# Loads of the second product's streamed weights moved from SyncE's queue to GpSimd's

### Which function is being tuned?

```python
def _moe2_ref(x, w_gate, w1, w2):          # 2304 tokens, D 512, 8 experts, F 1024
    logits = x @ w_gate
    ...                                    # P: 8 rounds of row and column scaling
    out = np.zeros((N, D), dtype=np.float32)
    for e in range(E):
        h = np.maximum(x @ w1[e], 0.0)     # first product
        ye = h @ w2[e]                     # second product
        out += P[:, e:e + 1] * ye
    return out.astype(np.float32)
```

### What was edited?

`load_stages` and its waits move from SyncE's program to GpSimd's, which until now only makes constants. GpSimd then walks through the 32 passes by itself, its first loads free to go as soon as the last `stages_out` store has landed. The loads, their order within a pass, sizes, buffers and semaphores are the same.

```diff
@@ SyncE
-            def load_stages(n, group):
-
-                if n == 0:
-                    sp.wait_ge(turn_out, 16 * ALL_PAIRS)
-                    if group in (0, 3):
-                        sp.wait_ge(combined, 2 * SUMS)
-                else:
-                    sp.wait_ge(stage_done, taken_no(n - 1, max(STAGE_LOADS[group]), 2))
-                if n < HALVES:
-                    for k in (2 * n, 2 * n + 1):
-                        sp.wait_ge(pair_dn_out[k % PAIRS], 16 * (k // PAIRS + 1))
-                at = STAGE_PLACE.index(STAGE_LOADS[group][0])
-                sp.dma_start(...).then_inc(stage_loaded[group], 16)
...
-                if 2 <= step < 2 + len(STAGE_LOADS):
-                    load_stages(0, (1, 2, 0, 3)[step - 2])
                 if step == 6:
                     store_first()
                 n, j = divmod(step - STAGE_LAG, PRODUCTS)
-                for group in range(len(STAGE_LOADS)):
-                    if 0 <= n < 2 * HALVES - 1 and j == max(STAGE_LOADS[group]):
-                        load_stages(n + 1, group)
@@ GpSimd
+            def load_stages(n, group):
+
+                if n == 0:
+                    pool.wait_ge(turn_out, 16 * ALL_PAIRS)
+                    if group in (0, 3):
+                        pool.wait_ge(combined, 2 * SUMS)
+                else:
+                    pool.wait_ge(stage_done, taken_no(n - 1, max(STAGE_LOADS[group]), 2))
+                if n < HALVES:
+                    for k in (2 * n, 2 * n + 1):
+                        pool.wait_ge(pair_dn_out[k % PAIRS], 16 * (k // PAIRS + 1))
+                at = STAGE_PLACE.index(STAGE_LOADS[group][0])
+                pool.dma_start(...).then_inc(stage_loaded[group], 16)
+
+            for group in (1, 2, 0, 3):
+                load_stages(0, group)
+            for n in range(1, 2 * HALVES):
+                for group in sorted(range(len(STAGE_LOADS)), key=lambda x: max(STAGE_LOADS[x])):
+                    load_stages(n, group)
```

More of the change, by code:

```diff
@@ L403, in load_block @@
                                  block_loaded[group], 16)
-            def load_stages(n, group):
-                if n == 0:
-                    sp.wait_ge(turn_out, 16 * ALL_PAIRS)
-                    if group in (0, 3):
-                        sp.wait_ge(combined, 2 * SUMS)
-                else:
-                    sp.wait_ge(stage_done, taken_no(n - 1, max(STAGE_LOADS[group]), 2))
-                if n < HALVES:
-                    for k in (2 * n, 2 * n + 1):
-                        sp.wait_ge(pair_dn_out[k % PAIRS], 16 * (k // PAIRS + 1))
-                at = STAGE_PLACE.index(STAGE_LOADS[group][0])
-                sp.dma_start(w_stages[group][:, :, :, :, :].rearrange("p r j x n -> p r (j x n)").bitcast(F32),
-                             stages_out[n % HALVES, :, :, at:at + len(STAGE_LOADS[group])].rearrange(
-                                 "p r j n -> p r (j n)")).then_inc(stage_loaded[group], 16)
             def put_out(kk, step):
@@ L569, in _ @@
                                     base=0, pattern=[[-1, P]], channel_multiplier=1).then_inc(const_made, 1)
+            def load_stages(n, group):
[9 more added lines that the diff above has]
+                at = STAGE_PLACE.index(STAGE_LOADS[group][0])
+                pool.dma_start(w_stages[group][:, :, :, :, :].rearrange("p r j x n -> p r (j x n)").bitcast(F32),
+                             stages_out[n % HALVES, :, :, at:at + len(STAGE_LOADS[group])].rearrange(
+                                 "p r j n -> p r (j n)")).then_inc(stage_loaded[group], 16)
+            for group in (1, 2, 0, 3):
[3 more added lines that the diff above has]
+                    load_stages(n, group)
         def dense_tiles(eng, tile):
```

### Where does the old version spend its time?

One profiled execution on the slowest core, in us unless ns is written; L12 is line 12 of the kernel. 1 busy time (PEld: TensorE's weight loads), 2 busy tenths in 40 slices (PEclk: granted clock), 3 DMA queues, 4 the chain that ended last, 5 costly groups with the idle time before them and its releaser, 6 DMA issues.

```text
span 1971.1 us, 34177 instructions
## 1 busy us (share of the span) xinstructions
PE 1934.1 (98%) x12829; PEld 1855.1 (94%) x12829; DVE 1401.3 (71%) x2733; ACT 801.6 (41%) x1520; POOL 0.8 (0%) x7
## 2 busy tenths in 40 slices
PE   6999999999999999999999999999999999999999
PEld 6999999999788888888889999999999999999999
DVE  5555454456688877877767777777777777777777
ACT  4433343344444444444434344344344344344342
POOL 0000000000000000000000000000000000000000
PEclk8999999999999999999999999999999999999999
DMA  5212120046777777878798777777789777777775
GB/s 182 64 50 66 38 86 1 33 160 238 281 293 292 288 304 305 308 303 312 302 379 281 254 245 250 251 246 251 252 301 333 254 242 252 254 243 250 254 242 181
DMA packets 134291, 449.46 MB, mean 228 GB/s; under 512 B 12528, under 2 KB 12528, under 8 KB 125936
## 3 DMA queue, kind: packets, MB, share of 16 engines
q1 hardware_dynamic: 134128, 447.28, 63.5%
HBM read 308.56 MB, written 138.67 MB: 227 GB/s over the span
## 4 chain that ended last, share of the span: by engine, by line
PE 89%; DVE 5%; DMA 3%; issue 1%; ACT 1%; SPq 0%; DVEq 0%; ACTq 0%
PE ps L827 33%; PE ps L985 24%; PE ps L863 12%; PE ps L718 10%; PE ps L736 9%; DMA w_block<-blocks_out 2%; PE ps L678 1%; PE ps L657 1%; DMA raw_dn<-in_w 1%; PE ps L664 0%; DVE w_dn_pairs L1470 0%; PE ps L756 0%; DVE relu L1602 0%; DVE hid_lo L1655 0%; DMA raw_up<-in_w 0%
## 5 line engine op out<-in xcount | busy, mean ns | idle before, releaser
L985 PE MATMUL ps<-w_stages,h 128*128 128x256 f32 x4032 | 549.3, 281 | 1.1 <-DVE x_or_acc L1830 1.1
L985 PEld LDWEIGHTS ps<-w_stages,h 128*128 128x128 f32 x4032 | 532.5, 189 | 1.2 <-DVE h L1761 1.2
L1830 DVE SCALAR_TENSOR_TENSOR x_or_acc<-ps,gate,x_or_acc 128x256 f32<-128x256 f32 x648 | 299.4, 480 | 30.9 <-PE ps L985 30.9
L827 PE MATMUL ps<-xe,w_block 128*128 128x384 f32 x1536 | 308.6, 336 | 0.7 <-DMA w_block<-blocks_out 0.7
L827 PEld LDWEIGHTS ps<-xe,w_block 128*128 128x128 f32 x1536 | 257.7, 188 | 1.5 <-issue 0.8
L863 PE MATMUL ps<-w_dn_pairs,hid_hi 128*128 128x512 f32 x768 | 241.5, 395 | 7.3 <-DVE hid_lo L1655 5.0
L827 PE MATMUL ps<-xf,w_block 128*128 128x384 f32 x1152 | 232.2, 336 | 4.8 <-DMA w_block<-blocks_out 4.7
L827 PEld LDWEIGHTS ps<-xf,w_block 128*128 128x128 f32 x1152 | 193.0, 188 | 6.7 <-issue 6.6
L1761 DVE TENSOR_TENSOR h<-s,h 128x384 fp32r<-128x384 f32 x256 | 141.5, 553 | 74.0 <-ACT h L1262 74.0
L863 PEld LDWEIGHTS ps<-w_dn_pairs,hid_hi 128*128 128x128 f32 x768 | 141.3, 189 | 26.9 <-DVE w_dn_pairs L1470 5.6
L863 PE MATMUL ps<-w_dn_pairs,hid_lo 128*128 128x512 f32 x384 | 153.3, 399 | 0.0
(11 more groups left out here) (153 smaller groups left out, 2510.2 us busy)
## 6 DMA issues: line engine op xcount, KB each, us to landing
w_stages<-stages_out SPq DMA_DIRECT2D x96, 1024.0 KB, 6.8
w_block<-blocks_out SPq DMA_DIRECT2D x128, 512.0 KB, 3.7
blocks_out<-w_pair SPq DMA_DIRECT2D x32, 1792.0 KB, 7.4
w_block<-blocks_out SPq DMA_DIRECT2D x192, 256.0 KB, 5.8
stages_out<-turned_parts SPq DMA_DIRECT2D x32, 1024.0 KB, 5.0
stages_out<-w_dn_pairs SPq DMA_DIRECT2D x32, 768.0 KB, 5.4
raw_dn<-in_w SPq DMA_DIRECT2D x34, 512.0 KB, 3.7
raw_up<-in_w SPq DMA_DIRECT2D x32, 512.0 KB, 3.7
```

The lines of the kernel that those rows point to most:

```text
L827: last = nc.tensor.matmul(bank, weights[:, c * P:(c + 1) * P], x_of(idx)[:, x, c * TILE:(c + 1) * TILE], start=(begins and c == 0 and m == ...
L985: last = nc.tensor.matmul(ps[:, at, 0:HALF], h[(2 * n + r) % RINGS][:, j, x, tokens], w_stage(j)[:, r, w, :], start=(j in (S1, A11, A12) a ...
L1830: nc.vector.scalar_tensor_tensor(out=dst, in0=ps[:, at, 0:HALF], scalar=scale, in1=dst, op0=ALU.mult, op1=ALU.add).then_inc(stage_taken, 1)
```

### How fast was the old version?

| | |
|---|---|
| median of three executions | 1967.84 us (1965.48 to 1968.59) |
| profiled execution | 1972.84 us |
| its span | 1971.1 us |
| TensorE busy, matmul | 1934.1 us (98%) |
| TensorE busy, weight load | 1855.1 us (94%) |
| VectorE busy | 1401.3 us (71%) |
| ScalarE busy | 801.6 us (41%) |
| GpSimd busy | 0.8 us |
| DMA queue q1 (SyncE): packets, MB, share of 16 engines | 134128, 447.28, 63.5% |
| w_stages loads of two blocks: KB each, median us to landing | 1024.0, 6.8 |
| mean granted clock of TensorE | 0.995 of full |

### Did it help?

Run time stayed within half a per cent, up by 0.21%.

The changed kernel takes 1971.9 us in the median of 20 executions (1966.8 to 1979.01), the kernel before 1968.35 us in as many (1964.46 to 1973.45). The ratio is 1.0021, with a 95% interval of 1.0011 to 1.0031: slower by about 4 us (2.2 to 6.1), against a forecast of no measurable change.

A forecast was written before the change was run, and what follows sets the result against it. The prediction took TensorE to bound the kernel, so only its waits for transfers could go: about 2.6 us saved at the changeover, taken as 1 us net after costs, giving 1967 us, range 1961 to 1975, no measurable change.

The forecast's parts named there:

- The sum of the prediction: Whole kernel: 1 us net saved, 1967 us; chances 0.2 faster, 0.58 the same, 0.22 slower.
- What bounds it: Last 950 us: TensorE is the limit, busy 349.45 of 350 us and 290.00 of 290; only its transfer waits can go.
- The place: TensorE's four waits for w_block, 5.3 us from 900 us on, were all put at the changeover near 1020 us.
- The tight buffer: Steady part: tightest buffer refilled over 16.9 us against a median landing of 6.8 us, so 10 us to spare.
- The gain: Changeover: blocks on their own queue need not follow four stage loads, saving about 2.6 us of waits (1.98 and 0.66).
- the costs: Changeover: four stage loads going out at once on full DMA engines, plus an unknown cost of issuing from GpSimd.
- The slower story: Changeover: two queues share full DMA engines, blocks land later, three waits of 2 us more, 1974 us; chance of slower 0.22.

### Why was the prediction wrong?

**Main cause.** The sum of the prediction was 1 us saved, 1967 us; the kernel took 1971.9 us, about 4 us over the 1968.35 us before. On one queue the loads land in the order in which they are issued; on two queues the loads of the second take their part of full DMA engines at once and overtake earlier loads of the first. At the reload of the tokens for the third tile, near 1470 us, the engines are full (407 GB/s before, 408 after), and the stage loads on GpSimd's queue took 36.9% of them. The token load that TensorE came to wait for took 16.57 us in place of 11.5, and TensorE was ready for it after 13.3 us. TensorE then idled 3.46 us between 1475 and 1495 us, and 3.12 us in a second profile, against 0.55 us in the kernel before: 2.6 to 2.9 us of the 4 us lost. With only the three stage loads that meet the tokens moved to GpSimd's queue, a token landing of 16.3 us and 2.49 us of waits came back; with those three moved back alone tokens landed within 13.0 and 13.9 us, no wait for them over 0.26 us was left (1.04 and 2.07 us of idle time were, nearly all for `w_block`), and the kernel took 1.0005 (0.9991 to 1.0018) and 1.0009 (0.9992 to 1.0025) of the time before, in two sets of executions, in place of 1.0021.

The Trainium skill states the rule in "DMA: Bandwidth & Descriptors", section "Queues, rings and completion order": each DMA engine goes round-robin between the queues that have work for it, packet by packet. The traces agree: while both queues had packets all the time, SyncE's moved 590 and GpSimd's 589, and with ScalarE's as the second queue it was 500 and 499.

**What bounds it.** The prediction said that TensorE is the limit, and that in the steady part a later landing of the stage loads has time to spare. That held: from 1500 to 1940 us TensorE is busy 440.00 of 440.00 us in both kernels, as it is from 1060 to 1300. So the stage loads issued by GpSimd in those stretches cost nothing there. A cost once per execution outside the span doesn't show either: the device time exceeds the span by 2.41 us on average with the change and by 2.30 us without.

**The place.** This is the step that failed. The prediction put all of TensorE's four waits for a transfer, 5.3 us, at the changeover near 1020 us where the streaming starts, and looked for the effect there alone. Three of the four lie there, 4.78 us. The fourth, 0.55 us for `w_block`, ended at 1490.12 us, at the next reload of tokens, and the prediction's own rows had it: TensorE busy 349.45 of the 350 us from 1300. It was the sign of a second place where the DMA engines are full and the landing is only just in time. What the moved loads do to the token loads there was put at nothing, without a reason; it measured about 3 us of waiting.

**The tight buffer.** The prediction took the stage buffers, with 16.9 us to refill and 10 us to spare, for those to watch. They were the ones the change helped (14.1 to 11.1 us at the reload). The tight ones are the token buffers that share the queue: 13.3 us to refill, up to 12.6 us taken before the change. The prediction asked how late the moved loads may come, not whom they delay.

**The gain.** About 2.6 us was to be saved at the changeover, as blocks no longer queue behind stage loads, and 1 us net of the costs. TensorE's idle time from 1000 to 1040 us was 4.92 us in the kernel before and 3.66 and 3.90 us in two profiles of the changed one. But two kernels that keep the old order of loading there showed 3.89 and 3.23 us, and three more with the new order 3.34 to 3.58 us: 4.01 us on average against 3.59. The gain is 0.4 us if there is any, and this term was mis-sized by a factor of six.

**The slower story.** The prediction's strongest way to a slower kernel had the right mechanism: two queues share full DMA engines, blocks land later, three waits of 2 us more, 1974 us. It named the blocks at the first changeover; it was the tokens at the second reload, 3 us in place of 6. A slower kernel had been given a chance of 0.22. That 1971.9 us still lies between 1961 and 1975 us is luck as far as the mechanism goes: the sum did not hold this cost.

**The rest of the 4 us.** The profiles show less than the medians, within the interval of the ratio (2.2 to 6.1 us). From the first matmul on `w_block` to the end of the last matmul the kernel before took 964.25 us and the changed one 967.21 and 966.96 us in its two profiles: 2.96 and 2.71 us more, with the waits for tokens as the largest part. That rests on one profile of the kernel before, whose 4.92 us of idle time at the changeover is 1 to 1.7 us over that of the two kernels with the same order there, so the true cost may lie a microsecond higher. In the first profile of the changed kernel the granted clock fell to the 1.2 GHz level behind the 3.36 us of idle time: six matmuls that take 1.28 us elsewhere took 2.26 us, and the five microseconds from 1485 show a mean of 0.66. Behind 2.70 us of idle time in its second profile it did not fall there.

Most of the spread between executions arises ahead of the streamed part, to judge by the eight profiles of the kernel before, the changed one and the variants. The first matmul of that part started between 994.93 and 1004.21 us: at 1002.04 us or later in the four with a mean granted clock of 0.83 to 0.86 in the first 50 us, at 1000.33 us or earlier in the four with 0.97 there. The stretches between the changeover and the reload of the tokens, and behind that reload, take the same time in all eight within 0.8 us. Over all executions the mean granted clock is 0.9949 and 0.9952 in two sets of the changed kernel and 0.9960 in 35 executions of the kernel before, and among 20 executions of the changed kernel the three at 0.998 took 1966.8 to 1968.6 us and the three at 0.992 or less 1975.1 to 1979.0 us, some 1.5 us for 0.001. So a microsecond or so of the 4 can come from the clock; how much of that is chance in the first 50 us, and how much follows from the longer waits, no run separated.

For the same reason the time of one variant stays open. Holding the three loads behind the tokens brought the time back to 0.9995 (0.9979 to 1.0012), though its one profile shows 2.56 us of waiting for the held loads.

### To carry to other kernels

A single DMA queue is also a priority list: taking loads off it lets them overtake what is issued earlier. In this kernel that cost nothing where the DMA engines had room (a share of 0.75) and about 3 us where they were full. Before a stream gets a queue of its own, look for every stretch in which the DMA share is near 1, and compare the landing of each load there with the time until its buffer is read, for the loads that stay behind above all. A wait of half a microsecond in the trace before is the place to look first.

### What did the runs show of the hardware?

- Loads on one queue landed in the order of their issue, 26 of 26 around the token reload. While two queues had packets all the time, the DMA engines moved them one for one: 590 and 589 with GpSimd's as the second, 500 and 499 with ScalarE's. With either queue, what SyncE had issued earlier came later (`xe` landings up to 16.3 and 15.1 us, with three loads moved).
- A 1 MB load through GpSimd's queue landed after 7.2 us in the median, through SyncE's after 6.8 us; issuing it kept GpSimd 0.71 us and SyncE's queue 0.53 us.
- Executions of one kernel spread over 9 to 13 us, in step with their mean granted clock (0.991 to 0.999), which is more than the effect studied. In the profiles the spread lies in the first part: the first streamed matmul starts at 994.93 to 1004.21 us, with a mean clock of 0.83 to 0.97 in the first 50 us. Times counted from that matmul compare more closely than whole times.
